# Scores of the next attention tile behind the outputs of this one, in 64x64 tiles of the array

### What is the reference?

```python
def _attn_ref(r, k, v, w, u):              # B, H, S, D = 4, 8, 768, 48
    state = np.zeros((B, H, D, D))
    for t in range(S):
        kt, vt, rt = k[:, :, t], v[:, :, t], r[:, :, t]
        cur = np.einsum('bhd,bhe->bhde', u[None] * kt, vt)
        y[:, :, t] = np.einsum('bhd,bhde->bhe', rt, state + cur)
        state = w[None, :, :, None] * state + np.einsum('bhd,bhe->bhde', kt, vt)
    return y

def _moe_ref(x, w_in, w_out):              # 3072 x 384 -> 2048 -> 384
    h = np.maximum(x @ w_in, 0.0)
    return h * h @ w_out

def _moe2_ref(x, w_in, w_out, g_ln):       # 3072 x 384 -> 1024 -> 384
    h = x @ w_in
    solu = h * (softmax(h))
    ln = (solu - mean) / sqrt(var + 1e-6) * g_ln
    return ln @ w_out

def reference(...):
    x = attn(r, k, v, w, u) laid out as (B * S, H * D)
    return moe2(moe(x))
```

### What was edited?

The scores of tile i+1 are issued right behind the outputs of tile i, at f = 3, 6, 9 and 12, in 64x64 tiles of the array (16 matmuls in place of 8). One half of them goes to bank 7, the other to the `hidden` bank that is free at that moment; the next `hidden` but one then waits until VectorE has copied that half out (`borrowed_free`). The masked copy comes first, and the diagonal is put in by a second predicated copy on VectorE in place of the product on GpSimd. The state update goes to the unused columns of bank 5. The last block with attention leaves out the state update, which nothing reads. The first tile's scores stand alone at f = 0 of the first block.

```diff
-TILE_SLOTS = 3
+SLOTS = (3, 6, 9, 12)
...
-            return ((5, 6), (0, 1), (2, 3), (5, 6))[j] if early(i) else (5, 6)
-
-        ADDED = ps[:, 7, 0:PAIRS * D]
+            return ((5, 6), (0, 1), (2, 3), (5, 6))[j] if early(i) else (7, HB0 + j % 2)
+
+        def added_of(i, j):
+
+            return ps[:, 7, 0:PAIRS * D] if early(i) else ps[:, 5, 2 * C:2 * C + PAIRS * D]
...
-            def diagonal(i, j):
-                pool.wait_ge(ruk_summed, i + 1)
-                if not early(i):
-                    pool.wait_ge(att_done, i)
+            def diagonal(j):
+                pool.wait_ge(ruk_summed, j + 1)
                 sums = ruk[:, j].rearrange("p (q a) -> p a q", a=2)
                 for half in range(2):
-                    nc.gpsimd.tensor_tensor(attn_of(i, j)[half], ident[:].unsqueeze(1).to_broadcast([P, PAIRS, C]),
+                    nc.gpsimd.tensor_tensor(attn_of(j, j)[half], ident[:].unsqueeze(1).to_broadcast([P, PAIRS, C]),
...
-                diagonal(i, j)
-                decayed(i, j)
+                if not last:
+                    decayed(i, j)
...
-                    j, p = divmod(f - 1, TILE_SLOTS)
-                    if attention and 0 <= j < J and p == TILE_SLOTS - 1:
+                    if attention and f - 1 in SLOTS:
+                        j = SLOTS.index(f - 1)
                         copy_y((g + 1) * J + j, j)
...
             def sum_ruk(i, j):
                 dve.wait_ge(ruk_done, i + 1)
-                if not early(i):
-                    dve.wait_ge(diag_ready, 2 * i)
                 nc.vector.reduce_sum(ruk[:, j], rkv_of(i, j)[:, 0].rearrange("p (h d) -> p h d", d=D), AX_X).then_inc(
                     ruk_summed, 1)
+            def mask_ahead(i, j):
+
+                dve.wait_ge(scores_done, i + 1)
+                dve.sem_inc(mask_begun, 1)
+                for half in (1, 0):
+                    last = nc.vector.copy_predicated(attn_of(i, j)[half],
+                                                     causal[:].bitcast(I32).unsqueeze(1).to_broadcast([P, PAIRS, C]),
+                                                     ps[:, banks_of(i, j)[half]].rearrange("p (q n) -> p q n", n=C))
+                    if half:
+                        last.then_inc(borrowed_free, 1)
+
+            def diagonal(i, j):
+                dve.wait_ge(ruk_summed, i + 1)
+                dve.sem_inc(diag_begun, 1)
+                sums = ruk[:, j].rearrange("p (q a) -> p a q", a=2)
+                for half in range(2):
+                    nc.vector.copy_predicated(attn_of(i, j)[half],
+                                              ident[:].bitcast(I32).unsqueeze(1).to_broadcast([P, PAIRS, C]),
+                                              sums[:, half].unsqueeze(2).to_broadcast([P, PAIRS, C])).then_inc(masked, 1)
+
+            def attend(i, j):
+                mask_ahead(i, j)
+                sum_ruk(i, j)
+                diagonal(i, j)
+
             def update_state(i, j):
                 own = state[0:KR, j].rearrange("p (q n) -> p q n", n=D)
-                added = ADDED[0:KR].rearrange("p (q n) -> p q n", n=D)
+                added = added_of(i, j)[0:KR].rearrange("p (q n) -> p q n", n=D)
                 dve.wait_ge(att_done, i + 1)
+                if not early(i):
+                    dve.wait_ge(y_copied, i + 1)
...
-                    if attention and f == 0:
-                        sum_ruk((g + 1) * J, 0)
-                    if attention and 0 <= j < J and p == 0:
-                        mask((g + 1) * J + j, j)
-                    if attention and 0 <= j < J and p == TILE_SLOTS - 1:
-                        update_state((g + 1) * J + j, j)
-                        if j + 1 < J:
-                            sum_ruk((g + 1) * J + j + 1, j + 1)
+                    if attention and weights and f == 1:
+                        attend(J, 0)
+                    if attention and f - 1 in SLOTS:
+                        j = SLOTS.index(f - 1)
+                        i = (g + 1) * J + j
+                        if not (last and j == J - 1):
+                            mask_ahead(i + 1, (j + 1) % J)
+                        if not last:
+                            update_state(i, j)
+                        if not (last and j == J - 1):
+                            sum_ruk(i + 1, (j + 1) % J)
+                            diagonal(i + 1, (j + 1) % J)
...
             def scores(i, j):
                 mine, banks = rk_of(i, j), banks_of(i, j)
                 pe.wait_ge(rkT_scaled, i + 1)
-                if not early(i):
-                    pe.wait_ge(y_copied, i)
-                elif j == 3:
+                if j == 3:
                     pe.wait_ge(xT_lo_done, 1)
                 for q in range(PAIRS):
                     for half in range(2):
@@ -840,6 +871,17 @@
                                                 mine[rows, 0, q * C:(q + 1) * C], start=True, stop=True)
                 last.then_inc(scores_done, 1)
+            def scores_ahead(i, j):
+                mine, banks = rk_of(i, j), banks_of(i, j)
+                for q in range(PAIRS):
+                    for c in range(2):
+                        for half in range(2):
+                            rows, at = slice(half * HB, half * HB + D), q * C + c * HALF
+                            last = nc.tensor.matmul(ps[c * HB:(c + 1) * HB, banks[half], q * C:(q + 1) * C],
+                                                    mine[rows, 1, at:at + HALF], mine[rows, 0, q * C:(q + 1) * C],
+                                                    start=True, stop=True, skip_group_check=True)
+                last.then_inc(scores_done, 1)
...
-            def outputs(i, j):
-                mine, a, banks = rk_of(i, j), attn_of(i, j), banks_of(i, j)
-                pe.wait_ge(state_ready, i)
+            def outputs(i, j, g, f, last):
+                mine, a = rk_of(i, j), attn_of(i, j)
+                final = last and j == J - 1
+                pe.wait_ge(state_ready, (NB - 1) * J if last else i)
                 pe.wait_ge(masked, 2 * i + 2)
+                if not (isinstance(i, int) and i == J):
+                    pe.wait_ge(y_copied, i)
+                if not last:
+                    update(i, j)
+                if not final:
+                    pe.wait_ge(rkT_scaled, i + 2)
+                    pe.wait_ge(g_lo_done, g * FT1 + f + 2)
                 heads = [(half, c, b, 2 * (2 * c + b) + half) for b in range(2) for half in range(2) for c in range(2)]
-                update(i, j)
                 for half, c, b, h in heads:
-                    nc.tensor.matmul(ps[c * HB:c * HB + D, banks[half], b * C:(b + 1) * C],
+                    nc.tensor.matmul(ps[c * HB:c * HB + D, 5 + half, b * C:(b + 1) * C],
                                      rkv_of(i, j)[:, 2, h * D:(h + 1) * D], a[half][:, 2 * c + b],
                                      start=b == 0, stop=False, skip_group_check=True)
                 for half, c, b, h in heads:
                     q, rows = 2 * c + b, slice(half * HB, half * HB + D)
-                    last = nc.tensor.matmul(ps[c * HB:c * HB + D, banks[half], b * C:(b + 1) * C],
+                    done = nc.tensor.matmul(ps[c * HB:c * HB + D, 5 + half, b * C:(b + 1) * C],
                                             state[rows, j, q * D:(q + 1) * D], mine[rows, 0, q * C:(q + 1) * C],
                                             start=False, stop=True, skip_group_check=True)
-                last.then_inc(att_done, 1)
+                done.then_inc(att_done, 1)
+                if not final:
+                    scores_ahead(i + 1, (j + 1) % J)
...
+                    if attention and weights and f == 1:
+                        pe.wait_ge(borrowed_free, 1)
+                    if attention and f - 1 in SLOTS and not (last and f - 1 == SLOTS[-1]):
+                        pe.wait_ge(borrowed_free, g * J + SLOTS.index(f - 1) + 2)
                     if f + 1 < FT1:
                         hidden(g, f + 1, weights)
-                    j, p = divmod(f - 1, TILE_SLOTS)
-                    if attention and 0 <= j < J and p == 0:
-                        scores((g + 1) * J + j, j)
-                    if attention and 0 <= j < J and p == TILE_SLOTS - 1:
-                        outputs((g + 1) * J + j, j)
+                    if attention and weights and f == 0:
+                        pe.wait_ge(state_ready, J)
+                        pe.wait_ge(rkT_scaled, J + 1)
+                        pe.wait_ge(g_lo_done, 2)
+                        scores_ahead(J, 0)
+                    if attention and f in SLOTS:
+                        j = SLOTS.index(f)
+                        outputs((g + 1) * J + j, j, g, f, last)
...
-            with pe.Fori(1, NB - 1) as g:
+            with pe.Fori(1, NB - 2) as g:
                 block_of(g, True)
+            block_of(NB - 2, True, last=True)
```

(19 more changed lines are left out.)

### What did one profiled run look like?

How to read it: one execution, slowest core, us unless ns; L and a number is a source line. 1 busy time by engine, 2 the same in 40 slices (tenths; PEclk the granted TensorE clock), 3 DMA queues, 4 the chain that set the end, 5 groups by cost and what they waited for, 6 DMA issues and landing times.

```text
span 726.4 us, 12213 instructions
## 1 busy us (share of the span) xinstructions
PE 717.2 (99%) x4480; PEld 601.6 (83%) x4480; DVE 397.3 (55%) x666; ACT 277.2 (38%) x442; POOL 213.3 (29%) x194
## 2 busy tenths in 40 slices
PE   8999999999999999999999999999999999999997
PEld 6887788778888788877877888888899999999997
DVE  6575564444444345434534344366766666666663
ACT  2553344222322224222422234353544444444443
POOL 7644442544045514444155201000111111111110
PEclk9999999999999999999999999999999999999999
DMA  8625551232203420222223120030000000000000
GB/s 227 194 71 146 157 146 51 66 88 77 77 0 100 116 76 11 76 76 79 73 62 81 31 79 0 1 97 20 12 23 23 22 22 22 22 22 22 22 22 33
DMA packets 30634, 46.18 MB, mean 64 GB/s; under 512 B 3216, under 2 KB 22288, under 8 KB 30608
## 3 DMA queue, kind: packets, MB, share of 16 engines
q1 hardware_dynamic: 28736, 40.91, 19.5%
q10 hardware_dynamic: 1872, 4.92, 2.4%
HBM read 37.16 MB, written 8.65 MB: 63 GB/s over the span
## 4 chain that ended last, share of the span: by engine, by line
PE 95%; DVE 1%; ACT 1%; issue 0%; POOL 0%; POOLq 0%
PE ps L820 17%; PE ps L822 16%; PE ps L821 16%; PE ps L941 13%; PE ps L980 9%; PE ps L984 5%; PE ps L839 3%; PE ps L967 3%; PE ps L878 2%; PE ps L883 2%; PE ps L815 2%; PE ps L812 2%; PE ps L811 2%; PE ps L850 2%; PE ps L827 1%; PE ps L860 0%
## 5 line engine op out<-in xcount | busy, mean ns | idle before, releaser
L520 ACT ACTIVATE relu<-ps 128x512 f32<-128x512 f32 x96 | 57.3, 596 | 181.8 <-PE ps L822 175.3
L695 DVE SCALAR_TENSOR_TENSOR ps<-ps,relu 128x512 f32<-128x512 f32 x96 | 67.2, 700 | 97.6 <-ACT relu L520 97.6
L386 POOL TENSOR_TENSOR attn<-ident,ruk 128x512 f32<-128x512 f32 x42 | 43.0, 1046 | 224.3 <-DVE ruk L659 221.4
L820 PE MATMUL ps<-xT_hi,win_hi 128*128 128x512 f32 x270 | 105.0, 389 | 0.0
L821 PE MATMUL ps<-xT_lo,win_hi 128*128 128x512 f32 x270 | 105.0, 389 | 0.0
L822 PE MATMUL ps<-xT_hi,win_lo 128*128 128x512 f32 x270 | 105.0, 389 | 0.0
L820 PE MATMUL ps<-g_hi,wout_hi 128*128 128x512 f32 x252 | 102.4, 406 | 0.0
L822 PE MATMUL ps<-g_hi,wout_lo 128*128 128x512 f32 x252 | 98.5, 391 | 0.0
L821 PE MATMUL ps<-g_lo,wout_hi 128*128 128x512 f32 x252 | 98.4, 391 | 0.0
L436 POOL TENSOR_TENSOR rstd<-var,minus_half 128x1 f32<-128x1 f32 x24 | 13.2, 551 | 238.2 <-DVE var L751 238.2
L941 PE MATMUL ps<-win_hi,xs 128*128 128x512 f32 x288 | 83.0, 396 | 0.0
(11 more groups left out here) (147 smaller groups left out, 1192.6 us busy)
## 6 DMA issues: line engine op xcount, KB each, us to landing
rkv<-tok SPq DMA_DIRECT2D x20, 576.0 KB, 5.2
rkT<-rk SPq DMA_DIRECT2D x44, 192.0 KB, 3.4
out<-rkv SPq DMA_DIRECT2D x24, 192.0 KB, 1.9
x_heads<-y_heads SPq DMA_DIRECT2D x40, 96.0 KB, 4.3
xT<-x_heads SPq DMA_DIRECT2D x20, 192.0 KB, 2.5
x2T<-w_in ACTq DMA_DIRECT2D x6, 384.0 KB, 3.6
x2T<-w_out ACTq DMA_DIRECT2D x6, 384.0 KB, 3.3
rkT<-w_in SPq DMA_DIRECT2D x3, 512.0 KB, 3.8
```

Of the source, the lines that this page charges most:

```text
L386: nc.gpsimd.tensor_tensor(attn_of(i, j)[half], ident[:].unsqueeze(1).to_broadcast([P, PAIRS, C]), sums[:, half].unsqueeze(2).to_broadcast( ...
L520: nc.scalar.activation(relu[:], ps[:, HB0 + f % 2], ACT.Relu).then_inc(relu_done, 1)
L695: nc.vector.scalar_tensor_tensor(out=square, in0=square, scalar=0.0, in1=relu[:], op0=ALU.max, op1=ALU.mult).then_inc(square_done, 1)
L820: nc.tensor.matmul(out_ap, w_hi, x_hi, start=first, stop=False)
```

### How long did it take before?

| what | value |
| --- | --- |
| median of three runs | 728.18 us |
| profiled execution, its own time | 728.16 us |
| its span in the profile | 726.4 us |
| PE busy | 717.2 us, 99% of the span |
| VectorE busy | 397.3 us, 55% |
| ScalarE busy | 277.2 us, 38% |
| GpSimd busy | 213.3 us, 29% |
| predicated copy of scores (L650) | 44, mean 745 ns |
| diagonal on GpSimd (L386) | 42, mean 1046 ns |
| longest total wait of PE that the trace gives (L839) | 2.1 us |
| granted TensorE clock | full in every slice |

### What did the forecast say?

TensorE, busy 99% of the span, was taken as the bound. Merged tiles -3.9 us, state updates left out -1.6 and the start +1.6 sum to -3.9 us: 724.3 us forecast, range 721.5 to 727.2.

### Faster or slower?

The edit saved 0.7% of the run time.

The changed kernel takes 723.13 us (median of four runs, 721.77 to 723.67) against 728.19 us (also four runs); the ratio is 0.993, with a 95% interval of 0.9913 to 0.9948. The profiled execution took 723.67 us with a span of 721.7 us, 4.7 us less than the span of before.

What follows compares the result with a forecast made beforehand.

Steps and rivals of the forecast that it cites:

- the gain of a tile: Scores merged behind outputs on TensorE: a tile drops from about 1.31 + 2.15 to 1.1 + 2.15, 0.2 us; 19 give 3.9 us.
- one edge saved, the small shape worth nothing: Merged scores and outputs on TensorE: one edge of about 0.2 us goes; 32 small matmuls take probably 1.1 us.
- The state updates left out: Four state updates left out on TensorE give 4 x 0.39 = 1.6 us.
- The start: First scores at step 0: hidden of step 2 waits for VectorE's bank copy, 1.3 us, 1.6 with the bank wait.
- The diagonal that left GpSimd: GpSimd's diagonal work, which the change moves to VectorE, was off the path; no time was counted for its removal.
- later tiles should not wait: After the first tile, a whole project of 2.04 us covers the borrowed bank's copy of 0.75 us, so no wait.
- The time on the other side: VectorE reaches the copy late in all first-block tiles and small tiles save nothing: about 731 us; slower had chance 0.08.

### Why was the prediction right, and where its terms were not?

The time fell by 5.1 us where 3.9 us was forecast, inside the range. But two errors nearly cancelled, and that the time came out this near is luck: the gain of a tile was taken at half its size, and a wait of later tiles was ruled out that the trace shows.

**The main cause: scores and outputs of a tile cost TensorE 3.05 us in one slot with the scores in 64x64 tiles, where they cost 3.50 us in two slots with wide scores.** A tile makes TensorE leave its stream of `hidden` and `project` groups, the nine matmuls each of the layer pair's two layers (2.04 us a group when nothing stands between them). Counted from start to start with the slowed groups on both sides, a tile cost before 1.32 us for its scores (2.14 + 1.09 + 2.17 - 4.08) and 2.18 us for its outputs (2.14 + 1.95 + 2.17 - 4.08), 3.50 us together. After the change the joint slot costs 3.05 us (2.13 + 2.83 + 2.17 - 4.08). That is 0.45 us a tile, 8.55 us for the 19 joined tiles, where 3.9 us was forecast.

- **The place pays by itself, the 64x64 shape only at the new place.** The scores can stand apart, in a slot of their own, or joined, behind the outputs of the tile before; and they can be wide (48x128) or in 64x64 tiles. The four arrangements, each measured in a trace, cost per tile: apart and wide 3.50 us; apart and in 64x64 tiles 3.47 us (that kernel took 727.66 us, no difference from before); joined and wide 3.29 us (that kernel took 730.11 us, slower than before, with more waits); joined and in 64x64 tiles 3.05 us. Wide scores behind the 64x64 state matmuls begin 0.58 us after these began, 64x64 scores 0.48 us after. The Trainium skill, "TensorEngine Tiling (Array Packing)", Key Properties, says that a change of the tiling mode drains the array; by that rule the step without a change of mode should be shorter, and the trace agrees with these 0.10 us. That the drain is what they are isn't shown, since the wide scores also load weights of twice as many columns.
- **The step that was mis-sized: one edge saved, the small shape worth nothing.** The prediction took 0.2 us a tile, from the joined place alone, and 1.1 us for the small matmuls. The joined place alone gave 0.21 us, as it said; together it was 0.45 us. The small shape gave 0.24 us more in the joined slot: 0.11 us from the 32 small matmuls (0.98 us in place of 1.09 us for the 16 wide ones), 0.10 us at the entry and 0.02 us on the project behind, to rounding.
- **The state updates left out: right.** Slots of the last block with attention take 2.47 us, not 2.83 us; four times 0.36 us is 1.44 us, 1.6 us was forecast.
- **The start: right in the sum, not in its parts.** The first tile's scores have to wait for the bank they borrow, and the `hidden` behind them for the copy that frees it. A wait of 0.3 us for the bank and one of 1.3 us for the copy were forecast; 0.84 and 0.79 us were measured. With the slowed groups around them it is 2.0 us, 1.6 us was forecast. The bank was late because VectorE's split of the weights took 3.14 us beside GpSimd's scaling, where it took 0.95 us before: the relu that VectorE goes on with was ready at 41.44 us, and VectorE took it up at 42.11 us, so some 0.6 us of the 0.84 us is this hold, an estimate. The diagonal that left GpSimd was off the path, as the prediction said, but it had kept the scaling back until 48.31 us.
- **The step that failed: "later tiles should not wait".** It looked at the borrowed bank alone, and there it was right: only the first copy of the borrowed half made TensorE wait. It did not follow VectorE on to the next `g_lo`, the low part of the activations that each `project` reads. Behind the masked copy stand the diagonal copies, taken at 0.745 us each; a copy of the diagonal that runs beside GpSimd's scaling took up to 3.908 us. Five project groups of the third and fourth block wait for the late `g_lo`; from slot to slot these five tiles are 3.4 us longer than the others. The 0.745 us was the length of masked copies, which read the scores in PSUM, and one pair of these ran beside the scaling in 1.40 us without being held; the diagonal copies read both inputs in SBUF. The trace of before had a sign: the weight split at 46.00 us, also an instruction with two inputs in SBUF, took 1.48 us beside GpSimd's diagonal, and a split at 39.12 us, with GpSimd idle, 0.95 us.
- **That GpSimd is the cause is shown.** With its scaling kept back until the diagonal is in, and no work taken away, every diagonal copy took 722 to 756 ns, the five waits were gone, and the span fell from 721.7 to 718.3 us. Side by side on one chip the times were 723.59 and 720.58 us. The Trainium skill, "SBUF — State Buffer", Who interferes with whom, says that a VectorE instruction with two inputs from SBUF contends with a GpSimd instruction that reads SBUF, and that the ports the two engines share are an exclusive lock. The trace agrees: the diagonal copy reads a mask and sums from SBUF and was held, while the `g_lo` subtraction, which has one input in PSUM, kept its 0.69 us in all 96 places, also at 66.92 us, wholly beside a scaling (66.14 to 68.55 us).

Added up for the two profiled executions: 8.55 + 1.44 us gained, 0.25 us from a first `hidden` that began earlier (38.60 against 38.85 us), less 2.0 us at the start and 3.4 us of held copies, gives 4.8 us; the spans differ by 4.7 us. The time on the other side that the prediction named, 731 us with all tiles of the first block waiting, did not come: in that block only the first tile waited.

### What carries over to other kernels?

Where small matmuls interrupt a long stream, look at the shape of the neighbours: put pieces of one array shape directly behind each other, and price the joined slot, not the piece by itself. When work moves to an engine that has time to spare, follow that engine's program order to the next thing the bottleneck waits for. And price a moved instruction by what will run beside it: a VectorE copy with two SBUF inputs took up to five times its length when GpSimd was busy, and taking work off GpSimd let its next instructions run earlier, beside VectorE's.

### What did the runs show of the hardware?

- A held pair of diagonal copies took one of two lengths: 4.53 to 4.57 us, when the second copy ended behind the scaling and the first product of GpSimd, or 3.56 to 3.60 us, when it ended behind the scaling alone. The three traces in which GpSimd is not kept back (the changed kernel twice, and the wide scores at the new place) hold 18 pairs of the first length, each with a project group behind it that waits for `g_lo`, and 8 of the second, none with such a wait.
- A pause of GpSimd behind the scaling does not decide between the two: in five of the 8 shorter holds the product followed the scaling at once and was long itself (1.40 to 1.50 us in place of 1.01 us). What decides is open.
- It goes the other way as well: the GpSimd product beside the end of the held copy took 1.37 us, and 1.01 us with GpSimd kept back. A scaling that began at 267.62 us, late in a pair of copies that began at 266.92 us, took 2.89 us in place of 2.41 us, while the pair took its usual 1.37 us.
- 64x64 tiles did not make the scores much faster by themselves: 1.04 us against 1.10 us in a slot of their own.
